# Channel attention with two MLPs: q and k loaded as one tile, a pair, fourteen chunks of three and a pair, with another order of use

**Profile.** The page is one execution under the profiler, slowest core; times in us unless marked ns, Lnnn a source line. Parts: engine busy times, 40 slices in busy tenths (PEclk is TensorE's granted clock), DMA queues, the critical chain, the costliest instruction groups (busy, mean ns, idle before and its releaser), DMA issues.

```text
span 1019.7 us, 13197 instructions
## 1 busy us (share of the span) xinstructions
PE 1014.8 (100%) x4608; PEld 858.5 (84%) x4608; DVE 724.4 (71%) x1195; ACT 675.8 (66%) x1189; POOL 31.4 (3%) x38
## 2 busy tenths in 40 slices
PE   9999999999999999999999999999999999999998
PEld 8888888888888888888888888888888888888887
DVE  6999766667667666666558677867777777777665
ACT  7898877777777777777666556555555556555454
POOL 5700000000000000000000000000000000000000
PEclk9999999999999999999999999999999999999999
DMA  9800121140130131125361001002002002000001
GB/s 364 315 21 22 33 81 48 51 137 32 67 137 31 68 121 49 68 77 190 114 210 63 1 25 58 1 1 80 1 1 81 1 1 82 1 1 35 6 0 42
DMA packets 33874, 69.27 MB, mean 68 GB/s; under 512 B 2832, under 2 KB 18704, under 8 KB 33808
## 3 DMA queue, kind: packets, MB, share of 16 engines
q1 hardware_dynamic: 33232, 67.25, 18.9%
q10 hardware_dynamic: 576, 1.18, 0.3%
HBM read 44.56 MB, written 23.86 MB: 67 GB/s over the span
## 4 chain that ended last, share of the span: by engine, by line
PE 99%; DMA 0%; ACT 0%; ACTq 0%; issue 0%
PE psum L537 32%; PE psum L539 32%; PE psum L538 32%; PE psum L544 3%; DMA qk<-in_k 0%; PE psum L589 0%; ACT out_buf L1022 0%; PE psum L600 0%; ACTq L740 0%; PE psum L591 0%
## 5 line engine op out<-in xcount | busy, mean ns | idle before, releaser
L885 ACT ACTIVATE g_hi<-g 128x496 fp32r<-128x496 f32 (+1 forms) x384 | 237.7, 619 | 200.1 <-DVE g L1196 76.3
L1186 DVE TENSOR_TENSOR g_lo<-g,g_hi 128x496 fp32r<-128x496 f32 (+1 forms) x384 | 260.2, 678 | 137.7 <-ACT g_hi L885 135.4
L537 PE MATMUL psum<-g_hi,wout_hi 128*128 128x496 f32 (+1 forms) x768 | 295.4, 385 | 0.0
L539 PE MATMUL psum<-g_hi,wout_lo 128*128 128x496 f32 (+1 forms) x768 | 295.4, 385 | 0.0
L538 PE MATMUL psum<-g_lo,wout_hi 128*128 128x496 f32 (+1 forms) x768 | 295.4, 385 | 0.0
L539 PE MATMUL psum<-xop_hi,win_lo 128*128 128x496 f32 (+1 forms) x672 | 258.5, 385 | 0.0
L537 PE MATMUL psum<-xop_hi,win_hi 128*128 128x496 f32 (+1 forms) x672 | 258.4, 385 | 0.0
L538 PE MATMUL psum<-xop_lo,win_hi 128*128 128x496 f32 (+1 forms) x672 | 258.4, 385 | 0.0
L537 PEld LDWEIGHTS psum<-g_hi,wout_hi 128*128 128x128 f32 x768 | 144.2, 188 | 26.6
L538 PEld LDWEIGHTS psum<-g_lo,wout_hi 128*128 128x128 f32 x768 | 144.2, 188 | 26.5
L539 PEld LDWEIGHTS psum<-g_hi,wout_lo 128*128 128x128 f32 x768 | 144.2, 188 | 26.5
(11 more groups left out here) (105 smaller groups left out, 694.4 us busy)
## 6 DMA issues: line engine op xcount, KB each, us to landing
up_parts<-park_up SPq DMA_DIRECT2D x8, 896.0 KB, 4.3
qk<-in_q SPq DMA_DIRECT2D x15, 384.0 KB, 9.4
qk<-in_k SPq DMA_DIRECT2D x13, 384.0 KB, 10.8
stage_o<-in_w_out SPq DMA_DIRECT2D x16, 256.0 KB, 3.4
down_parts<-park_down SPq DMA_DIRECT2D x8, 512.0 KB, 2.9
raw<-in_vT SPq DMA_DIRECT2D x8, 496.0 KB, 4.8
x_tiles<-out_buf SPq DMA_DIRECT2D x8, 496.0 KB, 2.9
raw<-x_tiles SPq DMA_DIRECT2D x8, 496.0 KB, 4.2
```

The lines of the kernel that those rows point to most:

```text
L537: pe.matmul(out, a_hi, b_hi, start=start and i == 0, stop=False, **more)
L539: last = pe.matmul(out, a_lo, b_hi, start=False, stop=stop and i == len(operands) - 1, **more)
L885: act.activation(g_hi[:, tile, 0:W], g[:, tile, 0:W], ACT.Copy).then_inc(g_hi_made[tile], 1)
L1186: dve.tensor_tensor(g_lo[:, tile, 0:W], g[:, tile, 0:W], g_hi[:, tile, 0:W].bitcast(F32), ALU.subtract).then_inc(g_split[tile], 1)
```

**Timings so far.**

| what | value |
|---|---|
| median of three runs | 1022.17 us |
| lowest and highest of them | 1021.4 and 1022.65 us |
| profiled execution, its span (its only time on record) | 1019.7 us |
| TensorE busy | 1014.8 us (100%) |
| VectorE busy | 724.4 us (71%) |
| ScalarE busy | 675.8 us (66%) |
| GpSimd busy | 31.4 us (3%) |
| chain of work that ended last, on TensorE | 99% |

**Task.**

```python
def _attn_ref(q, k, v, tau):                      # q, k, v: 1 x 6016 x 256
    qn = q / (np.linalg.norm(q, axis=1, keepdims=True) + 1e-06)
    kn = k / (np.linalg.norm(k, axis=1, keepdims=True) + 1e-06)
    s = kn.transpose(0, 2, 1) @ qn / tau          # 256 x 256
    s = s - s.max(-1, keepdims=True)
    a = np.exp(s)
    a /= a.sum(-1, keepdims=True) + 1e-09
    return (v @ a).astype(np.float32)

def _moe_ref(x, w_in, w_out):                     # 256 -> 2048 -> 256
    r = np.maximum(x @ w_in, 0.0)
    return ((r * r) @ w_out).astype(np.float32)

def _moe2_ref(x, w_in, w_out):
    h = x @ w_in
    return (np.maximum(0.01 * h, h) @ w_out).astype(np.float32)

def reference(q, k, v, tau, ...):
    x = _attn_ref(q, k, v, tau).reshape(6016, 256)
    return _moe2_ref(_moe_ref(x, ...), ...)
```

**Patch.** The two edge tiles become chunk 0 (one tile) and the first two of chunk 1 (a pair), and the last chunk, 16, is a pair too; the chunks of three in between are numbered 2 to 15. Other chunks are split (5, 7, 10, 12, 14 for 3, 6, 8, 10, 12), and TensorE uses 10, 7 and 12 in a row. ScalarE casts the high part of chunk 10, as it did of chunk 8. The tail uses 13, 16 and 14, and the matmuls that sum the squares stand ahead of the last tile of chunk 16 in the first half, as they stood ahead of the last tile of chunk 14. Single tiles of the old scheme had semaphores of their own; now chunk 0 has its own slot and chunk c has slot (c - 1) % 8.

```diff
@@ -16,18 +16,17 @@
 TOKEN_TILES = 12
 QK_SLOTS = 8
 QK_TILES = 3
-EDGES = 2
-MAIN_CHUNKS = (0, 1, 2, 4, 3, 5, 7, 6, 9, 11, 8, 10)
-TAIL_CHUNKS = (13, 14, 12)
-SPLIT_CHUNKS = (3, 6, 8, 10, 12)
+SIZES = (1, 2) + (3,) * 14 + (2,)
+MAIN_CHUNKS = (0, 1, 2, 3, 4, 6, 5, 8, 9, 11, 10, 7, 12, 15)
+TAIL_CHUNKS = (13, 16, 14)
+SPLIT_CHUNKS = (5, 7, 10, 12, 14)
 SPLIT_PLACES = (2, 0, 1, 3, 2)
-CAST_BY_ACT = 8
+CAST_BY_ACT = (10,)
 EARLY_CHUNKS = 2
-EDGES_AFTER = 2
 SQ_BANKS = 6
 WARM_UP = 6
...
@@ -158,7 +158,7 @@
         qk = at("qk", [P, QK_SLOTS, 2, QK_TILES, C], F32, o_xh0)
         sq_sum = at("sq_sum", [P, 2, 2, C], F32, o_xh0 + 49152)
-        edge = at("edge", [P, EDGES, 2, C], F32, o_xh0 + 55296)
+        first_tile = at("first_tile", [P, 2, 1, C], F32, o_xh0 + 55296)
         split_places = (o_win_hi + 7168, o_win_lo + 7168, o_wout_hi, o_wout_hi + 12288)
...
-        edge_loaded = [sem(f"edge_loaded{t}") for t in range(EDGES)]
-        qk_loaded = [sem(f"qk_loaded{i}") for i in range(QK_SLOTS)]
...
+        def slot_of(c):
+            return (c - 1) % QK_SLOTS if c > 0 else QK_SLOTS
+        def tiles_of(c):
+            return qk[:, slot_of(c), :, 0:SIZES[c], :] if c > 0 else first_tile[:, :, :, :]
+        def chunk_tokens(c):
+            return bass.ds(sum(SIZES[0:c]), SIZES[c])
...
@@ -351,26 +363,14 @@
         @block.sync
         def _(sp):
-            def chunk_tokens(c):
-                return bass.ds(EDGES + c * QK_TILES, QK_TILES)
-            def load_chunk(c):
-                if c >= QK_SLOTS:
+            for c in range(EARLY_CHUNKS):
+                sp.dma_start(tiles_of(c)[:, 0, :, :], q_t[:, chunk_tokens(c), :]).then_inc(qk_loaded[slot_of(c)], 16)
+            for c in range(EARLY_CHUNKS, QK_CHUNKS):
+                if c > QK_SLOTS:
                     wait_taken(sp, c - QK_SLOTS)
-                    sp.wait_ge(squared, square_of(c - QK_SLOTS, QK_TILES - 1) + 1)
+                    sp.wait_ge(squared, square_of(c - QK_SLOTS, SIZES[c - QK_SLOTS] - 1) + 1)
                 for i, src in enumerate((q_t, k_t)):
-                    sp.dma_start(qk[:, c % QK_SLOTS, i, :, :], src[:, chunk_tokens(c), :]
-                                 ).then_inc(qk_loaded[c % QK_SLOTS], 16)
-            sp.dma_start(edge[:, 0, 0, :], q_t[:, 0, :]).then_inc(edge_loaded[0], 16)
-            for c in range(EARLY_CHUNKS):
-                sp.dma_start(qk[:, c, 0, :, :], q_t[:, chunk_tokens(c), :]).then_inc(qk_loaded[c], 16)
-            for c in range(EARLY_CHUNKS, QK_CHUNKS):
-                load_chunk(c)
-                if c == EDGES_AFTER:
-                    for i, src in enumerate((q_t, k_t)):
-                        sp.dma_start(edge[:, 1, i, :], src[:, 1, :]).then_inc(edge_loaded[1], 16)
+                    sp.dma_start(tiles_of(c)[:, i, :, :], src[:, chunk_tokens(c), :]).then_inc(qk_loaded[slot_of(c)], 16)
...
@@ -495,22 +495,21 @@
                                base=0, pattern=[[-1, P]], channel_multiplier=1).then_inc(constants, 1)
             for n, c in enumerate(SPLIT_CHUNKS):
-                slot = c % QK_SLOTS
-                cast_here = QK_TILES * sum(d != CAST_BY_ACT for d in SPLIT_CHUNKS[:n])
+                cast_here = QK_TILES * sum(d not in CAST_BY_ACT for d in SPLIT_CHUNKS[:n])
                 def low(t):
-                    if c == CAST_BY_ACT:
-                        pool.wait_ge(act_hi, t + 1)
+                    if c in CAST_BY_ACT:
+                        pool.wait_ge(act_hi, QK_TILES * CAST_BY_ACT.index(c) + t + 1)
                     else:
                         pool.wait_ge(tile_hi, cast_here + t + 1)
-                    pool.tensor_tensor(qk_lo[n][:, :, t, :], qk[:, slot, :, t, :], qk_hi[n][:, :, t, :].bitcast(F32),
+                    pool.tensor_tensor(qk_lo[n][:, :, t, :], tiles_of(c)[:, :, t, :], qk_hi[n][:, :, t, :].bitcast(F32),
                                        ALU.subtract).then_inc(chunk_split, 1)
                 if SPLIT_PLACES[n] in SPLIT_PLACES[:n]:
                     wait_used(pool, SPLIT_CHUNKS[SPLIT_PLACES.index(SPLIT_PLACES[n])])
-                pool.wait_ge(qk_loaded[slot], 32 * (c // QK_SLOTS + 1))
+                wait_loaded(pool, c)
                 for t in range(QK_TILES):
-                    if c != CAST_BY_ACT:
-                        pool.tensor_copy(qk_hi[n][:, :, t, :], qk[:, slot, :, t, :]).then_inc(tile_hi, 1)
+                    if c not in CAST_BY_ACT:
+                        pool.tensor_copy(qk_hi[n][:, :, t, :], tiles_of(c)[:, :, t, :]).then_inc(tile_hi, 1)
                     if t > 0:
                         low(t - 1)
...
@@ -544,9 +543,8 @@
                 return pe.matmul(gram[b], kt[:, b * P:(b + 1) * P], qt, start=start, stop=stop, skip_group_check=True)
             def gram_chunk(b, c, t):
-                slot = c % QK_SLOTS
                 if c not in SPLIT_CHUNKS:
-                    return gram_half(b, qk[:, slot, 0, t, :], qk[:, slot, 1, t, :], False, False)
+                    return gram_half(b, tiles_of(c)[:, 0, t, :], tiles_of(c)[:, 1, t, :], c == 0, False)
                 n = SPLIT_CHUNKS.index(c)
                 pe.wait_ge(chunk_split, QK_TILES * n + t + 1)
...
@@ -556,34 +554,25 @@
             def wait_chunk(c):
                 if c not in SPLIT_CHUNKS:
-                    pe.wait_ge(qk_loaded[c % QK_SLOTS], 32 * (c // QK_SLOTS + 1))
+                    wait_loaded(pe, c)
             fill = nc.const_aps.tensor(1.0, [P, P], F32)
             for i in range(WARM_UP):
                 pe.matmul(gram[0][:, 0:P], fill, fill, start=True, stop=True)
-            def gram_edge(t):
-                pe.wait_ge(edge_loaded[t], 32)
-                for b in range(CB):
-                    gram_half(b, edge[:, t, 0, :], edge[:, t, 1, :], t == 0, False)
-            gram_edge(0)
             for c in MAIN_CHUNKS:
                 wait_chunk(c)
-                for t in range(QK_TILES):
+                for t in range(SIZES[c]):
                     for b in range(CB):
                         last = gram_chunk(b, c, t)
                 last.then_inc(chunk_used, 1)
-                if c == EDGES_AFTER:
-                    gram_edge(1)
             for c in TAIL_CHUNKS:
                 wait_chunk(c)
-                for t in range(QK_TILES):
-                    if c == TAIL_CHUNKS[-2] and t == QK_TILES - 1:
+                for t in range(SIZES[c]):
+                    if c == TAIL_CHUNKS[-2] and t == SIZES[c] - 1:
                         pe.wait_ge(constants, 1)
                         pe.wait_ge(chunk_added, TILES - 1)
                         pe.matmul(q_sums, ones[:, :], sq_sum[:, 0, 0, :], start=True, stop=True).then_inc(q_sums_ready, 1)
@@ -737,10 +726,8 @@
         @block.scalar
         def _(act):
-            act.dma_start(edge[:, 0, 1, :], k_t[:, 0, :]).then_inc(edge_loaded[0], 16)
             for c in range(EARLY_CHUNKS):
-                act.dma_start(qk[:, c, 1, :, :], k_t[:, bass.ds(EDGES + c * QK_TILES, QK_TILES), :]
-                              ).then_inc(qk_loaded[c], 16)
+                act.dma_start(tiles_of(c)[:, 1, :, :], k_t[:, chunk_tokens(c), :]).then_inc(qk_loaded[slot_of(c)], 16)
             act.wait_ge(constants, 1)
             act.activation(warm[:, 0:1], ones[:, 0:1], ACT.Sqrt)
@@ -756,18 +743,16 @@
                 act.activation(place, held, ACT.Square).then_inc(squared, 1)
             for c in range(QK_CHUNKS):
-                slot = c % QK_SLOTS
-                act.wait_ge(qk_loaded[slot], 32 * (c // QK_SLOTS + 1))
-                if c == CAST_BY_ACT:
-                    high = qk_hi[SPLIT_CHUNKS.index(c)]
+                wait_loaded(act, c)
+                if c in CAST_BY_ACT:
+                    n = SPLIT_CHUNKS.index(c)
+                    high = qk_hi[n]
+                    if SPLIT_PLACES[n] in SPLIT_PLACES[:n]:
+                        wait_used(act, SPLIT_CHUNKS[SPLIT_PLACES.index(SPLIT_PLACES[n])])
                     for t in range(QK_TILES):
-                        act.activation(high[:, :, t, :], qk[:, slot, :, t, :], ACT.Copy).then_inc(act_hi, 1)
-                for t in range(QK_TILES):
-                    square_tile(square_of(c, t), qk[:, slot, :, t, :])
-                if c == EDGES_AFTER:
-                    for t in range(EDGES):
-                        act.wait_ge(edge_loaded[t], 32)
-                        square_tile(square_of(c, QK_TILES + t), edge[:, t, :, :])
+                        act.activation(high[:, :, t, :], tiles_of(c)[:, :, t, :], ACT.Copy).then_inc(act_hi, 1)
+                for t in range(SIZES[c]):
+                    square_tile(square_of(c, t), tiles_of(c)[:, :, t, :])
             def weights_hi(n):
                 held, hi, _ = wi1_chunk(n)
```

More of the change, by code:

```diff
@@ L60, in channel_attention_two_mlps @@
     NT = N // P
-    QK_CHUNKS = (NT - EDGES) // QK_TILES
-    assert CB == 2 and FB == 16 and EDGES + QK_CHUNKS * QK_TILES == NT
+    QK_CHUNKS = len(SIZES)
+    assert CB == 2 and FB == 16 and sum(SIZES) == NT
```

(14 more changed lines are left out.)

**Effect.**

| | before | after |
|---|---|---|
| median, 21 runs each | 1021.67 us | 1023.17 us |
| lowest to highest | 1021.35 to 1023.32 us | 1022.7 to 1024.05 us |
| span of the profiled execution | 1019.7 us | 1021.0 us |
| TensorE busy | 1014.8 us | 1015.5 us |
| first sum of the squares starts | 38.51 us | 39.61 us |

What follows compares the result with a forecast made beforehand. The prediction took TensorE to bound the kernel, busy for 1014.8 of 1019.7 us. Its terms, -0.2 + 0.4 + 0.1 = 0.3 us, gave 1022.4 us, in a range of 1021.3 to 1023.5 us.

Steps and rivals of the forecast that it cites:

- TensorE bounds the kernel, its work is the same, only waits move: Whole kernel: TensorE busy 1014.8 of 1019.7 us; first 45 us keep 32 plain and 15 split tiles, so only waits move.
- The pair brings 0.2 us at the start: Start of loading: the pair could give back 0.94 us, some 0.65 us returns as a wait, 0.2 us gained.
- The gain at the start and the loss at chunk 11 are added up: First 45 us: 0.2 us gained at the start and 0.4 us lost at chunk 11 enter one sum.
- Chunk 11 is asked for before it has landed, 0.4 us lost: New order of use: chunk 11 wanted at about 25.2 us, lands at 25.9 us or earlier, 0.4 us lost.
- Three split chunks in a row cost no wait for GpSimd: Split chunks: GpSimd ends 7 near 24, 10 near 28, 12 near 33.5 us, each ahead of TensorE, no wait.
- The tail costs 0.1 us: Between sums and fold: TensorE has one half tile less, about 0.4 us, to do; 0.1 us of new wait.
- Nothing else moves: Rest of the kernel: the sum has only start, chunk 11 and tail terms, with none behind the fold.

Runs made afterwards that it cites:

- both edits: The changed kernel with chunk 7 used ahead of chunk 11 and the sums of the squares one tile earlier: 1022.40 us, ratio 1.0007.
- three tiles first: The changed kernel with sizes 1, fifteen times 3, and 1, the sums ahead of the last tile of chunk 13: 1023.11 us, ratio 1.0015.

**Why the prediction was right, and where it was not.**

**The main cause.** The changed kernel is 1.3 us slower (ratio 1.0013, 1.0007 to 1.0019) because TensorE reaches the matmuls that sum the squares 1.10 us later, at 39.61 instead of 38.51 us, and these start a chain over ScalarE, VectorE and the transposes that ends 6.31 us later with the fold, which starts at 45.92 instead of 44.97 us. From there the lateness goes nearly unchanged to the last matmul (0.91 us). Of the 1.10 us, 0.67 us comes from loads that TensorE waits for: it is 0.33 us late at the first split chunk, as the loads are slower at the start (339 instead of 409 GB/s between 4 and 6 us), and 0.34 us more by the sums, as chunk 11 is taken ahead of its turn and lands at 26.08 us, 0.37 us after TensorE could have begun it. The two are not independent: with a spare semaphore added, TensorE was 0.23 us earlier at the first split chunk and still began chunk 11 at 26.12 us and the fold at 45.91 us. The other 0.43 us comes from one more half tile that stands ahead of the sums; 0.15 us returns, as before the change the chain had that much slack. A further 0.36 us lies on SyncE behind the landing of the last store, between its last branch and the end of its drain; why is not known.

The forecast was 1022.4 us, 0.3 us slower than the measurement it started from, in a range of 1021.3 to 1023.5 us, and most likely no difference of over 0.2%. The time, 1023.17 us, lies in the range, and the ratio is within 0.2%. The range was met with some luck: the forecast started from 1022.17 us, the median of three runs, two of which were among the longer ones, and 21 runs gave 1021.67 us. From there the same forecast would have been 1022.0 us and its upper end 1023.0 us, under the measured time. The sum was too small by 1 us, and its terms fared differently:

- *TensorE bounds the kernel, its work is the same, only waits move.* Right: 1015.5 us busy instead of 1014.8 us, and all of the difference until the last matmul was made before the fold.
- *The pair brings 0.2 us at the start.* This step failed, in size and in sign. The pair was there at 5.2 us, not at 4.9, and the next chunk at 7.66 us, not at 7.3, so the first split chunk came 0.33 us late for its place. With a chunk of three put back behind the single tile, it came at 18.69 us behind 16 tiles, within 0.1 us of the pace of before. The estimate took the landings from a mean rate between two rows; between 4 and 6 us the loads moved 330 to 370 GB/s in the six programs with a pair there and 401 to 409 GB/s in the four without.
- *The gain at the start and the loss at chunk 11 are added up.* This failed too. Chunk 11 begins when it has landed; with the spare semaphore, TensorE came to it 0.23 us earlier and only waited longer. A gain of 0.2 us at the start would have been lost again there.
- *Chunk 11 is asked for before it has landed, 0.4 us lost.* Right in mechanism and near in size. It could have begun at 25.75 us and landed at 26.08 us, where 25.2 and 25.9 us were forecast. With chunk 7 ahead of it the stretch from the first split chunk to chunk 15 was 0.48 us shorter, and the time 0.6 us lower (1022.55 us). In two other executions with the changed order the stretch was 0.24 us and 0.70 us longer than with chunk 7 ahead, so its size varies. The order alone is not the cause: with the new sizes and the old order the kernel took 1023.18 us, as TensorE waited 0.44 us for another chunk that was taken ahead of its turn.
- *Three split chunks in a row cost no wait for GpSimd.* Right for TensorE, nine tiles in 6.66 us. What was missed is that GpSimd ends 0.66 us later, as its first chunk lands later (it starts at 13.76 instead of 12.59 us), and that VectorE's subtraction of the weights, which runs beside it for 0.69 instead of 0.18 us, then takes 1.77 instead of 1.26 us. This stands just behind the main cause: with the sums moved earlier and chunk 7 ahead, TensorE was at the sums at 38.48 us, in time, and the fold still came 0.31 us late (1022.40 us), held by VectorE.
- *The tail costs 0.1 us.* Right in mechanism, too small. The half tile costs 0.43 us ahead of the sums and gets 0.15 us back behind them, and the transposes wait 0.19 us for the exponentials. In the kernel before, the sums half a tile later moved the fold by 0.34 us, of which 0.2 us is the edit's by estimate, and the median by 0.35 us (an interval on the time that includes no change). In the changed kernel, the sums half a tile earlier took the fold from 45.92 to 45.27 us and 0.7 us off the time (1022.50 us), which includes an execution that was luckier at chunk 11.
- *Nothing else moves.* This step was silent and it failed: 0.36 us of the span lies behind the landing of the last store. From the last matmul's start to the end it is 4.0 us in all of seven programs with the new loading code that were profiled, and 3.6 to 3.7 us in three with the old, while the store lands 3.20 to 3.21 us behind that matmul in all ten. The difference is on SyncE, where from the last branch to the drain it is 0.43 to 0.45 us instead of 0.14 to 0.15 us. One more semaphore moved neither.

**What to carry to other kernels.**

When the work of the bounding engine is unchanged, look for the point where a chain over other engines starts and ends, here the sums and the fold, and count for each input of its first step how much slack it has: two were within 0.1 us of each other in the kernel before, so mending one only hands the limit to the other. While the engine runs close behind the loads, a smaller first chunk does not help unless the one behind it also comes earlier, and a chunk taken ahead of its turn is paid for in waits. Such waits did not add up here: the last landing that the engine waited for took in what was won or lost ahead of it. Split a loss by starts of like work in both traces, as the idle time shown beside a row can be well under what the stretch really lost (0.21 of 0.37 us).

**What the hardware showed.**

VectorE's subtraction of 128x1024 values, both operands in SBUF, grew with the time that GpSimd's last subtraction ran beside it:

| GpSimd beside it | the subtraction took |
|---|---|
| not at all (GpSimd ended at 37.50 us, old order with new sizes) | 1.22 us |
| 0.18 us (kernel before) | 1.26 us |
| 0.56 us (sums a tile earlier) | 1.65 us |
| 0.69 us (changed kernel) | 1.77 us |
| 0.74 us (both edits) | 1.82 us |
| 1.04 us (three tiles first) | 2.13 us |

Less some 0.14 us, all of the overlap is added, as if VectorE's subtraction stood still meanwhile; GpSimd's last two took 2.49 to 2.54 us in all ten programs. VectorE's additions of squares, 128x512 with one operand in PSUM, took 0.69 us beside GpSimd (37.83 us, changed kernel) as well as without it (37.68 us, old order with new sizes). The Trainium skill, SBUF — State Buffer, section "Who interferes with whom", says that a VectorE instruction with two SBUF inputs contends with a GpSimd instruction that reads SBUF. The table agrees.

The chain from q_den to the fold took 5.24 to 5.34 us in all ten profiled kernels, whichever of its inputs came last. And the landings of the first chunks differ by some tenths between executions: the chunk behind the pair was begun at 7.66 us in one of them and at 8.15 us in another.
